# Splitting w_out: remainders from VectorE to GpSimd, its second half loaded and rounded earlier, and mid_row stored earlier

### Which function is being tuned?

```python
x = fft(fft(x, axis=1), axis=2).real          # x: 4 x 3008 x 256, float32
h = x.reshape(12032, 256) @ w_in              # w_in: 256 x 2048
g = h * (1.0 / (1.0 + exp(-h)))               # Silu
out = g @ w_out                               # w_out: 2048 x 256
```

### What does the change do?

`store_w_mid` is issued right after `store_um`, ahead of the second part of `a_first` and of the wait for `um_stored`. The second half of w_out is issued by ACT after `round_eo(3)`, no longer by SP. ACT rounds parts 2 and 3 of w_out ahead of the first Silu; before, they came ahead of the second and the third. POOL makes all four parts of `wo_lo`, ahead of its first `split_g`; DVE makes none.

```diff
             store_um()
+            store_w_mid()
             store_a_first(slice(FIRST_ROWS, ROWS), 0, SLOTS)
             sp.wait_ge(um_stored, 16)
             load_mid(0, 0)
-            store_w_mid()
             load_e_mid()
-            load_wout(sp, 1)
             load_mid(0, 1)
...
+            for part in range(WO_PARTS):
+                f = slice(part * FB // WO_PARTS, (part + 1) * FB // WO_PARTS)
+                pool.wait_ge(wo_hi_ready, part + 1)
+                nc.gpsimd.tensor_tensor(wo_lo[:, f, :], wout[:, f, :], wo_hi[:, f, :].bitcast(f32),
+                                        ALU.subtract).then_inc(wo_lo_ready, 1)
             pool.nop().then_inc(g_lo_ready, SEED)
...
             round_eo(2)
             round_eo(3)
+            load_wout(act, 1)
             round_wo(0)
             round_eo(4)
...
             round_wo(1)
             round_eo(5)
+            round_wo(2)
             for r in range(LAG):
                 half, _, read, _ = ring_slot(FIRST_SLOT + r)
                 if r < 2:
                     round_eo(6 + r)
-                if r > 0:
-                    round_wo(1 + r)
+                if r == 0:
+                    round_wo(3)
                 silu(0, r, half, read)
...
-            def split_wo(part):
-                f = slice(part * FB // WO_PARTS, (part + 1) * FB // WO_PARTS)
-                dve.wait_ge(wo_hi_ready, part + 1)
-                rest(wo_lo[:, f, :], wout[:, f, :], wo_hi[:, f, :]).then_inc(wo_lo_ready, 1)
...
             for t in range(4):
                 split_eo(t)
-            split_wo(0)
             split_eo(4)
             for parity in range(2):
                 split_uv(0, 0, parity, (UV_SLOT + parity) % 2, 0)
-            split_wo(1)
             split_eo(5)
...
                 if r < 2:
                     split_eo(6 + r)
-                if r > 0:
-                    split_wo(1 + r)
```

### Where does the old version spend its time?

The page is one execution under the profiler, slowest core; times in us unless marked ns, Lnnn a source line. Parts: engine busy times, 40 slices in busy tenths (PEclk is TensorE's granted clock), DMA queues, the critical chain, the costliest instruction groups (busy, mean ns, idle before and its releaser), DMA issues.

```text
span 851.5 us, 10120 instructions
## 1 busy us (share of the span) xinstructions
PE 840.2 (99%) x3848; PEld 693.7 (81%) x3848; DVE 437.3 (51%) x659; ACT 431.7 (51%) x477; POOL 540.0 (63%) x304
## 2 busy tenths in 40 slices
PE   7999999999999999999999999999999999999998
PEld 5578878888878788887878888888888888888998
DVE  5574544555445445554535544555544555545553
ACT  2565455454555455445454555544555544554553
POOL 1089977557997646898755555556655566556554
PEclk9999999999999999999999999999999999999999
DMA  8851031224103114202220200150300200100101
GB/s 299 247 173 52 1 108 47 60 87 155 44 15 131 42 53 151 85 25 53 103 60 25 87 1 1 50 169 1 112 1 0 97 1 0 50 1 1 50 0 38
DMA packets 36318, 56.98 MB, mean 67 GB/s; under 512 B 5565, under 2 KB 17997, under 8 KB 36269
## 3 DMA queue, kind: packets, MB, share of 16 engines
q1 hardware_dynamic: 34686, 54.24, 19.9%
q10 hardware_dynamic: 1584, 2.10, 0.7%
HBM read 33.14 MB, written 23.18 MB: 66 GB/s over the span
## 4 chain that ended last, share of the span: by engine, by line
PE 94%; DMA 3%; DVE 1%; issue 1%; ACT 1%; SPq 0%; DVEq 0%
PE acc L543 20%; PE acc L545 20%; PE acc L549 20%; PE ring L510 10%; PE ring L511 10%; PE ring L512 10%; PE ring L505 2%; PE ring L470 2%; DMA xin<-x_dev 1%; DMA a_scr<-a_first 1%; DMA w_mid<-mid_row 0%; PE ring L492 0%; DVE base L793 0%; DMA e_mid<-w_mid 0%; DVE h L798 0%
## 5 line engine op out<-in xcount | busy, mean ns | idle before, releaser
L426 POOL TENSOR_TENSOR g_lo<-g,g_hi 128x1024 fp32r<-128x1024 f32 (+1 forms) x192 | 453.5, 2362 | 289.1 <-ACT g_hi L689 288.0
L687 ACT ACTIVATE g<-h 128x1024 f32<-128x1024 f32 (+1 forms) x192 | 200.2, 1043 | 377.3 <-DVE h L798 375.9
L793 DVE SCALAR_TENSOR_TENSOR base<-u_mid,e_mid,ring 128x512 f32<-128x512 f32 (+1 forms) x192 | 141.3, 736 | 325.4 <-PE ring L512 323.5
L549 PE MATMUL acc<-g_lo,wo_hi 128*128 128x512 f32 (+1 forms) x768 | 296.0, 385 | 0.0
L545 PE MATMUL acc<-g_hi,wo_lo 128*128 128x512 f32 (+1 forms) x768 | 295.9, 385 | 0.0
L543 PE MATMUL acc<-g_hi,wo_hi 128*128 128x512 f32 (+1 forms) x768 | 295.8, 385 | 0.0
L689 ACT ACTIVATE g_hi<-h 128x1024 fp32r<-128x1024 f32 (+1 forms) x192 | 197.0, 1026 | 0.3 <-PE acc L549 0.2
L549 PEld LDWEIGHTS acc<-g_lo,wo_hi 128*128 128x128 f32 x768 | 144.2, 188 | 27.6 <-POOL g_lo L426 0.2
L543 PEld LDWEIGHTS acc<-g_hi,wo_hi 128*128 128x128 f32 x768 | 144.2, 188 | 27.3
L545 PEld LDWEIGHTS acc<-g_hi,wo_lo 128*128 128x128 f32 x768 | 144.2, 188 | 27.2
L797 DVE TENSOR_TENSOR h<-base,ring 128x512 f32<-128x512 f32 (+1 forms) x192 | 129.9, 677 | 6.6
(11 more groups left out here) (57 smaller groups left out, 431.3 us busy)
## 6 DMA issues: line engine op xcount, KB each, us to landing
xin<-x_dev SPq DMA_DIRECT2D x28, 512.0 KB, 6.0
out_t<-out_sb SPq DMA_DIRECT2D x44, 256.0 KB, 2.8
a_in<-a_scr SPq DMA_DIRECT2D x48, 128.0 KB, 2.4
far<-uv SPq DMA_DIRECT2D x16, 240.5 KB, 2.7
uv<-far SPq DMA_DIRECT2D x3, 1024.0 KB, 8.0
a_scr<-a_out SPq DMA_DIRECT2D x6, 480.0 KB
a_scr<-a_out SPq DMA_DIRECT2D x6, 360.0 KB
u_mid<-mid_rows SPq DMA_DIRECT2D x8, 256.0 KB, 4.5
```

The costliest lines, as they stand in the source:

```text
L426: nc.gpsimd.tensor_tensor(g_lo[n % LAG][:, :, w], g[:, r % 2, :, w], g_hi[n % LAG][:, :, w].bitcast(f32), ALU.subtract).then_inc(g_lo_read ...
L549: end = nc.tensor.matmul(acc[:, a, cols], wo_hi[:, f, w], g_lo[n % LAG][:, s, cols], start=False, stop=f == FB - 1)
L687: nc.scalar.activation(g[:, r % 2, :, w], h[:, r % 2, :, w], ACT.Silu)
L793: nc.vector.scalar_tensor_tensor(base[:, r % 2, w], u_mid[j][:, w], e_mid[:, f:f + 1], ring[:, half, 0, w], ALU.mult, ALU.add).then_inc(ba ...
```

### How long did it take before?

| what | value |
|---|---|
| time, median of 3 runs | 853.99 us |
| the profiled execution: its time | 853.63 us |
| its span | 851.5 us |
| PE busy | 840.2 us (99%) |
| DVE busy | 437.3 us (51%) |
| ACT busy | 431.7 us (51%) |
| POOL busy | 540.0 us (63%) |
| granted TensorE clock, mean | 1.00 |
| DMA, mean over the span | 67 GB/s |
| PE's share of the chain that ended last | 94% |

### Faster or slower?

Run time stayed within half a per cent, up by 0.45%.

The changed kernel takes 858.47 us, the median of five runs (854.39 to 858.79), against 853.99 us before: a ratio of 1.0045, 95% interval 1.0032 to 1.0058. It is 4.5 us slower. Four of the five runs lie between 858.14 and 858.79 us with a mean granted clock of 0.996; the fifth took 854.39 us with a clock of 1.000.

What follows compares the result with a forecast made beforehand. TensorE was taken to bound the kernel; 0.8 us lost at the first g_lo against about as much or somewhat more won at the third h gave a likeliest gain of 0.3 us, 853.7 us, range 852.2 to 855.2 us.

Steps and rivals of the forecast that it cites:

- only TensorE's idle time in the lead-in can be won, some 2 us: TensorE, busy 840.2 of 851.5 us, hardly stops behind the lead-in; two stops plus pipeline refills there give about 2 us.
- the two stops for h: TensorE's lead-in waits before 43.45 (0.79 us) and 48.44 us (0.49 us); both were to go or be swallowed.
- the early load takes bandwidth from the transfers that `e_mid` queues behind: Second half of w_out, issued near 29.7 us while a_first is stored and u_mid loaded, slows those transfers; lands near 38.
- it would land near 38 us: Landing of w_out's second half; POOL's work behind it puts the first g_lo use at about 46.2 us, not 45.40.
- The sum: 0.8 us lost at first g_lo, about as much or somewhat more won at the third h; likeliest gain 0.3 us.
- POOL's row of subtractions costs 0.8 us at the first `g_lo`: After w_out lands, a 1.04 us round, two wo_lo parts and g_lo, 2.39 us each, delay its first use 0.8 us.
- the first stop goes because `e_mid` comes earlier: The 0.79 us stop before 43.45 goes if e_mid lands before 38.55; its first preceding DMA is issued some 2 us earlier.
- The strongest way to slower: w_out lands only at 40, shifting first Silu and POOL's subtractions by 2 us: 856.0 us; chance of slower 0.11.

### Why was the prediction wrong?

The prediction was 853.7 us, no change within 0.2%, in a range of 852.2 to 855.2 us; measured were 858.47 us.

The main cause: the second half of w_out, 1 MB, is now on its way while `a_in` is loaded, for which TensorE waits; where the load was placed otherwise, `e_mid` came late. In the profiled run of the change `a_in` landed 4.0 us later, TensorE stopped 5.2 us for it instead of 0.9, and then it ran at half its clock until 41 us, which cost 2.8 us more. While TensorE stood still, nearly all of that megabyte passed, and between 31 and 33 us the queue that carries `a_in` moved 0.01 MB. With that load left out and all the rest of the change kept, the kernel took 852.15 us, 1.7 us less than before; with only that load moved (earlier, and to ACT's queue) and all the rest as before, 858.56 us.

- **That only TensorE's idle time in the lead-in can be won, some 2 us: right.** Behind the late `a_in` the trace of the change is 1.9 us shorter, and without the load the kernel gains 1.7 us, part of which may come from the megabyte that it no longer moves. DVE, rid of `wo_lo`, makes the third h in time: neither of the two stops for h, 0.79 and 0.49 us before, is left in the change, and without the load only the first is, at 0.3 us.
- **That the early load takes bandwidth from the transfers that `e_mid` queues behind: the step that failed.** The mechanism was named, but it was priced only in the landing of w_out itself, and the only victims named were those that `e_mid` queues behind. The four loads of `a_in`, issued from 27.55 us on and landed by 31.3 before, were not named; the load was put at 29.7 us, where ACT had begun to round w_out, when all four were already issued. ACT's queue issued it at 28.43 us, when the first of the two activations just ahead of it in ACT's program had only begun, and so it fell among the loads of `a_in`.
- **That it would land near 38 us, and that lateness reaches the time only through the first `g_lo`: wrong.** It landed at about 35.5 us, earlier than forecast, and did more harm, not less: it moved in the same stretch as `a_in`. Issued behind `a_in` instead, it landed at 40.5 us and made `e_mid` late, and the kernel took 856.87 us. The sum had no term for a stop of TensorE on `a_in` or `e_mid` (4.0 us longer in the change), and none for the half clock behind it (2.8 us).
- **That POOL's row of subtractions costs 0.8 us at the first `g_lo`: wrong for the profiled run.** TensorE waited 0.2 us for `g_lo` in the change. POOL's row set the first Silu back by 0.15 us, but all of it came behind the late `a_in`; what the row would cost behind a w_out that lands late without holding up TensorE was not measured.
- **That the first stop goes because `e_mid` comes earlier: not shown to be so.** Without the load `e_mid` was issued 2.5 us earlier and landed 0.15 us earlier. That the bytes queued ahead of it on SP, `a_first` and `u_mid`, set its landing is the likeliest reason; it was not tested. Of what the first stop lost there (0.79 to 0.26 us), 0.17 us came from an earlier h and the rest from TensorE, which began later on `a_in` in that execution (31.66 instead of 31.31).
- **The strongest way to slower, 856.0 us, by w_out landing only at 40 and shifting the first Silu and POOL's row: not the way it went.** w_out landed earlier than forecast, not later. With TensorE kept busy by idle matmuls during the same wait for `a_in`, the clock stayed at 1.00 and the kernel took 856.04 us, 2.4 us less than the change; that this is the forecast's 856.0 is chance, for its loss is the wait for `a_in`.

What stays open: why one of the five runs of the change took 854.39 us, at a mean clock of 1.000. It has no trace. In the one trace of the kernel with the load alone moved `a_in` was issued 1.30 us ahead of w_out, not 0.84 us, or 0.94 as with the idle matmuls, and TensorE waited 1.9 us for it, not 5.2, so a few tenths of a microsecond in the order of issue may decide the victim; that was not tried by itself. That trace also lacks the earlier store of `mid_row`, whose part in the lateness of `a_in` beside the load was not separated. And the load was moved earlier and to another queue at once: what it costs at the same time on SP's queue, behind `a_in`, was not measured.

### What carries over to other kernels?

A load that is moved earlier is not free because its target has time: list every transfer in flight in the window into which it moves, those issued before it too, and ask which of them an engine on the path is waiting for. Here the DMA engines were 96% busy between 30.0 and 33.2 us even before the change, and the megabyte put there took 7 to 10 us to land and came out of the other transfers. And price a stop of TensorE with what its clock does behind it: here 4 us of wait came with 2.8 us of half clock, and idle matmuls in the stop took 2.4 us off the time.

### What did the runs show of the hardware?

- A DMA on ACT's queue was issued ahead of the end of activations that precede it in ACT's program: at 28.43 us, when the first of the two activations of `round_eo(3)` ahead of it had just begun (28.42) and the second had not (28.92). In the kernel with the load alone moved it was the same (28.32 us, beside an activation begun at 28.31). Here the place of the DMA in ACT's program did not tell when it started.
- A load on a second queue can hold up loads already issued on the first: of four loads of 128 KB on SP's queue the last landed some 2.4 us after its issue at 28.86 us before, and 6.35 us after its issue at 28.91 us with 1 MB on ACT's queue. The Trainium skill, "DMA: Bandwidth & Descriptors", section "Queues, rings and completion order", says that each DMA engine takes turns between the queues that have work for it. The trace agrees in that both queues were served from 33 us on and that the megabyte (35.5 us) and the loads ahead of it (35.3 us) landed at about the same time; but between 31 and 32 us all 375 packets were of ACT's queue, so no even turns are seen there. Whether SP's queue had packets ready then is not shown.
- The clock fell to 0.50 in or behind three stops: in the last part of the one of 5.2 us (the change), behind the one of 2.27 us (the load alone moved), and behind the one of 2.59 us (the load issued after `a_in` had landed), there when TensorE was at work again and ahead of the next stop of 0.88 us. It did not fall behind the stops of 0.79 and 0.49 us of the kernel before, nor behind one of 1.90 us with the load alone moved.
- `e_mid` is 8 KB, and it took 2.8 us to land in the kernel before, 5.2 in the change without the load and 8.7 with the load issued after `a_in` had landed. Its own size does not set that time; that the bytes queued around it do is likely, but was not tested.
